# Turning queries and keys in 32x32 squares on VectorE instead of on TensorE

### What does this kernel compute?

```python
q_d = q.reshape(B, H, Sd, 4, D).mean(axis=3)        # Sd = 144; k_d, v_d alike
out_d = sm_attn(q_d, k_d, v_d)                      # softmax(scale * q k^T) v, scale = 1 / sqrt(64)
out_up = np.repeat(out_d, 4, axis=2)
mask = np.abs(pos[:, None] - pos[None, :]) < 4
scores = np.where(mask, scale * np.matmul(q, k.transpose(0, 1, 3, 2)), -1e9)
attn = softmax(scores)
x = out_up + np.matmul(attn, v)                     # -> 2304 x 512
h = x @ w_in                                        # 512 x 2048
x = (np.maximum(h, 0) + alpha * np.minimum(h, 0)) @ w_out
xn = x / sqrt(mean(x * x) + 1e-6) * rms_g
g = xn @ w_gate                                     # 512 x 1536
out = (g * sigmoid(g) * (xn @ w_val)) @ w_out2
```

### What does the change do?

In all groups (a half of a batch with its heads) but the first, the A steps are replaced by two: T turns the keys of a pair, Q its queries. Keys and queries are loaded so that each square of 32 positions by 32 columns lies on 32 partitions, in runs of 32 elements (128 bytes), four loads instead of two for a tile; one VectorE transpose then turns all squares of a tile, from SBUF to SBUF. ScalarE's copies out of the banks fall away, and the scale that the query copy applied goes into the exponentials. The first pair of each group is turned near the end of the block before (T in slot 27, Q in 29), the others in slots 4, 10, 16 and 5, 11, 17; A stood in slots 0 and 1, 6 and 7, and so on.

```diff
-    FILLS = (3, 1)
+    FILLS, SQ = 3, 32
...
-    SLOTS_OF_A = ((0, 0, 1), (6, 6, 7), (12, 12, 13), (18, 18, 19)), ((0,), (6,), (12,), (18,))
-    IN_SLOT = "BDCAFPE"
+    SLOT_OF_T, SLOT_OF_Q = (27, 4, 10, 16), (29, 5, 11, 17)
+    IN_SLOT = "BDCTQFPE"
...
-        q_tok = sb("q_tok", [PR, 2, 3, 2, D], f32, part1)
-        k_tok = sb("k_tok", [PR, 6, 2, D], f32, part1)
+        q_sq = sb("q_sq", [P, 2, HALF], f32, part1)
+        k_sq = sb("k_sq", [P, S], f32, part1)
...
         steps = [{s: [] for s in range(2 * C1)} for h in range(2)]
+        ahead = [{s: [] for s in range(2 * C1)} for h in range(2)]
         for h in range(2):
             for kind in IN_SLOT:
                 for p in range(G):
+                    if kind in "TQ":
+                        if kind == "Q" or h == 0:
+                            (steps if p else ahead)[h][(SLOT_OF_T if kind == "T" else SLOT_OF_Q)[p]].append((kind, p, 0))
+                        continue
...
         def load_k(eng, b, p, heads=(0, 1)):
...
+            else:
+                eng.wait_ge(s_kt, G * b + p - G + BEGUN)
+                for e in heads:
+                    load_squares(eng, k_sq[:, :], e, kf[bass.ds(n0 + e, 1), :, :], s_k_in)
+
+        def load_squares(eng, dst, e, src, sem_in):
+            for j in range(D // SQ):
+                at = D * e + SQ * j
+                eng.dma_start(dst[at:at + SQ, :].rearrange("p (k c) -> p k c", c=SQ),
+                              src[:, :, SQ * j:SQ * j + SQ].rearrange("n (k r) c -> r (n k) c", r=SQ)
+                              ).then_inc(sem_in, 16)
...
             def load_q(b, h, p):
...
+                    else:
+                        load_squares(sp, q_sq[:, p % 2, :], e, src, s_q_in[p % 2])
...
             def after_step(b, h, kind, p, j, more):
-                if kind == "A" and j == 0:
+                if kind == "Q":
                     if p + 2 < G:
                         load_q(b, h, p + 2)
...
-                if kind == "A" and j == 2 and p + 1 < G:
-                    load_k(sp, b, p + 1)
-                    load_v4(b, p + 1)
+                if kind == "T":
+                    if p + 1 < G:
+                        load_k(sp, b, p + 1)
+                        load_v4(b, p + 1)
+                    elif more:
+                        load_k(sp, b + 1, 0)
...
                 if kind == "P":
                     drained(act, b, h, "B", p)
                     act.activation(sm[:, :, LOCAL:SCORES], sm[:, :, LOCAL:SCORES], ACT.Exp,
-                                   scale=1.0 / FACTOR ** 2).then_inc(s_expd, 1)
+                                   scale=SCALE / FACTOR ** 2).then_inc(s_expd, 1)
                 if kind == "E":
                     act.wait_ge(s_max, n + 1)
-                    act.activation(sm[:, :, 0:LOCAL], sm[:, :, 0:LOCAL], ACT.Exp).then_inc(s_exp, 1)
+                    act.activation(sm[:, :, 0:LOCAL], sm[:, :, 0:LOCAL], ACT.Exp, scale=SCALE).then_inc(s_exp, 1)
...
-                if kind == "A" and j == FILLS[h] - 1:
+                if kind == "T":
+                    m = G * b + p
+                    dve.wait_ge(s_k_in, 64 * m - 64 * (G - 1))
+                    dve.wait_ge(s_filled["B"], n - G + 1)
+                    dve.transpose(kT[:, p, :], k_sq[:, :]).then_inc(s_kt, 1)
+                    dve.wait_ge(s_kt, m - G + 1 + BEGUN)
+                if kind == "Q":
+                    dve.wait_ge(s_q_in[p % 2], 64 * (G * b + G // 2 * h + p // 2) - 64 * (G // 2 - 1))
+                    dve.wait_ge(s_filled["B"], n - 1)
+                    dve.transpose(qT[:, p % 2, :], q_sq[:, p % 2, :]).then_inc(s_qt, 1)
+                    dve.wait_ge(s_qt, n - G + 1)
+                if kind == "A" and j == FILLS - 1:
                     drained(dve, b, h, kind, p, j)
-                    if h == 0:
-                        dve.tensor_reduce(kd[:, p, :], kT[:, p, :].rearrange("p (s r) -> p s r", r=FACTOR),
-                                          axis=AX.X, op=ALU.add).then_inc(s_kd, 1)
+                if kind == "T" or kind == "A" and j == FILLS - 1:
+                    dve.tensor_reduce(kd[:, p, :], kT[:, p, :].rearrange("p (s r) -> p s r", r=FACTOR),
+                                      axis=AX.X, op=ALU.add).then_inc(s_kd, 1)
+                if kind == "Q" or kind == "A" and j == FILLS - 1:
                     dve.tensor_reduce(qd[:, p % 2, 0:SDH], qT[:, p % 2, :].rearrange("p (s r) -> p s r", r=FACTOR),
                                       axis=AX.X, op=ALU.add).then_inc(s_qd, 1)
...
+            def first_mlp(b, half, group, then=None, start=False, last=False):
+                if start:
+                    attention(*group, "Q", 0, 0)
                 for c in range(C1):
-                    run_steps(group, 2 * c)
+                    run_steps(group, then, 2 * c)
                     chunk_leaky(b, half, c)
-                    run_steps(group, 2 * c + 1)
+                    run_steps(group, then, 2 * c + 1)
```

More of the change, by code:

```diff
@@ L236, in attention_into_two_mlps_kernel @@
         s_drained = {kind: sem(f"s_drained_{kind}") for kind in "ABCD"}
+        s_kt = sem("s_kt")
+        s_qt = sem("s_qt")
         s_kd = sem("s_kd")
@@ L340, in parts_of @@
         def parts_of(h, kind):
-            return FILLS[h] if kind == "A" else 1
+            return FILLS if kind == "A" else 1
         def in_banks(order, ring):
@@ L368, in attention_into_two_mlps_kernel @@
                 for p in range(G):
-                    at = (SLOTS_OF_A[h][p] if kind == "A" else SLOT_OF_D[p:p + 1] if kind == "D"
-                          else [SLOT_OF_B[p] + s for s in SLOTS_AFTER_B[kind]])
+                    if kind in "TQ":
+                        if kind == "Q" or h == 0:
+                            (steps if p else ahead)[h][(SLOT_OF_T if kind == "T" else SLOT_OF_Q)[p]].append((kind, p, 0))
+                        continue
+                    at = SLOT_OF_D[p:p + 1] if kind == "D" else [SLOT_OF_B[p] + s for s in SLOTS_AFTER_B[kind]]
                     for j, slot in enumerate(at):
@@ L412, in step_count @@
         def step_count(b, h, kind, p, j):
-            if kind == "A":
-                return sum(FILLS) * G * b + (FILLS[0] * p + j if h == 0 else FILLS[0] * G + FILLS[1] * p + j) + 1
-            return unit(b, h, p) + 1
+            return (FILLS * p + j if kind == "A" else unit(b, h, p)) + 1
         def filled(eng, b, h, kind, p, j=0):
@@ L430, in load_k @@
             n0 = H * b + 2 * p
[L431 to L437, removed]
+            if is_first(b, 0):
+                for e in heads:
+                    eng.dma_start(k_tok_first[:, p, :, e, :], kf[bass.ds(n0 + e, 1), :, :]
+                                  .rearrange("n (r p) d -> p (n r) d", r=6)).then_inc(s_k_first[p], 16)
+            else:
+                eng.wait_ge(s_kt, G * b + p - G + BEGUN)
+                for e in heads:
+                    load_squares(eng, k_sq[:, :], e, kf[bass.ds(n0 + e, 1), :, :], s_k_in)
[5 more added lines that the diff above has]
+                              ).then_inc(sem_in, 16)
         BEGUN = 16
-        begun = [s_xlo, s_neg, s_g, s_glo, s_g_used, s_h, s_acc_act, s_acc_dve, s_x2_out]
+        begun = [s_kt, s_xlo, s_neg, s_g, s_glo, s_g_used, s_h, s_acc_act, s_acc_dve, s_x2_out]
         block = ctx.enter_context(nc.Block())
@@ L465, in load_q @@
                 n0 = H * b + 2 * p
[L466 to L470, removed]
+                if not is_first(b, h) and not (isinstance(b, int) and b == 0 and p < 2):
+                    sp.wait_ge(s_qt, unit(b, h, p) - G - 1)
                 for e in range(2):
-                    sp.dma_start(dst[:, :, e, :], qf[bass.ds(n0 + e, 1), h * HALF:(h + 1) * HALF, :]
-                                 .rearrange("n (r p) d -> p (n r) d", r=3)).then_inc(sem_in, 16)
+                    src = qf[bass.ds(n0 + e, 1), h * HALF:(h + 1) * HALF, :]
+                    if is_first(b, h):
+                        sp.dma_start(q_tok_first[:, p, :, e, :], src.rearrange("n (r p) d -> p (n r) d", r=3)
+                                     ).then_inc(s_q_first[p], 16)
+                    else:
+                        load_squares(sp, q_sq[:, p % 2, :], e, src, s_q_in[p % 2])
             def load_v4(b, p):
@@ L567, in after_step, with block1 @@
                         load_v(b + 1, 0, p + 2 - G)
-            def block1(b, half, group, more=True, pieces=False):
+            def block1(b, half, group, then=None, more=True, pieces=False):
                 for s in range(2 * C1):
@@ L573, in block1 @@
                         store_block1(*((b, 0) if half else (b - 1, 1)))
[L574 to L579, removed]
+                    if pieces and s == 0:
+                        after_step(*group, "Q", 0, 0, more)
+                        load_k(sp, 1, 0)
+                    for step in steps[group[1]][s]:
+                        after_step(*group, *step, more)
+                    if group[1] == 1 and s == SLOT_OF_T[0] and more:
```

(51 more changed lines are left out.)

### What did one profiled run look like?

How to read it: one execution, slowest core, us unless ns; L and a number is a source line. 1 busy time by engine, 2 the same in 40 slices (tenths; PEclk the granted TensorE clock), 3 DMA queues, 4 the chain that set the end, 5 groups by cost and what they waited for, 6 DMA issues and landing times.

```text
span 979.2 us, 19296 instructions
## 1 busy us (share of the span) xinstructions
PE 949.6 (97%) x6991; PEld 901.4 (92%) x6991; DVE 719.9 (74%) x1147; ACT 493.3 (50%) x1023; POOL 276.1 (28%) x299
## 2 busy tenths in 40 slices
PE   8889999999999999999999899999999999999998
PEld 7888999998999999999999899997999998999997
DVE  5887776675865767757647877888977898876665
ACT  6666544444445445444455566445556445544441
POOL 3666310001300012000033745246353264323300
PEclk9999999999999999999999999999999999999999
DMA  8931311103201023120022142222522221422201
GB/s 171 263 106 41 99 38 26 44 10 90 76 20 50 13 51 85 38 57 8 14 98 60 48 148 65 65 65 65 173 86 65 74 80 52 144 81 86 67 22 65
DMA packets 126033, 71.27 MB, mean 73 GB/s; under 512 B 61668, under 2 KB 115448, under 8 KB 125944
## 3 DMA queue, kind: packets, MB, share of 16 engines
q1 hardware_dynamic: 121800, 69.02, 24.6%
q10 hardware_dynamic: 4144, 1.03, 0.7%
HBM read 60.60 MB, written 9.44 MB: 72 GB/s over the span
## 4 chain that ended last, share of the span: by engine, by line
PE 81%; DVE 9%; issue 4%; ACT 3%; DMA 1%; POOL 1%; SPq 0%; DVEq 0%; ACTq 0%
PE banks L1506 23%; PE banks L1453 18%; PE banks L1439 17%; PE banks L1563 14%; PE banks L1420 2%; DVE pos L1140 2%; PE banks L1404 2%; PE banks L1396 1%; PE banks L1382 1%; PE banks L1391 1%; PE banks L1408 1%; PE banks L1425 1%; DVE tops_front L1175 1%; DVE g1lo L1147 1%; PE banks L1533 1%
## 5 line engine op out<-in xcount | busy, mean ns | idle before, releaser
L1563 PE MATMUL banks<-wo,g 128*128 128x512 f32 x648 | 156.3, 393 | 3.4 <-DVE yacc L1234 3.4
L1506 PE MATMUL banks<-tops_front,wst 128*128 128x384 f32 x864 | 153.7, 335 | 1.4 <-ACT snap L901 1.4
L1506 PEld LDWEIGHTS banks<-tops_front,wst 128*128 128x128 f32 x864 | 149.9, 188 | 2.3 <-ACT snap L901 2.3
L1563 PEld LDWEIGHTS banks<-wo,g 128*128 128x128 f32 x648 | 120.2, 188 | 30.4 <-DVE yacc L1234 7.0
L1453 PE MATMUL banks<-g1hi,W_front 128*128 128x288 f32 x640 | 145.1, 303 | 0.0
L1439 PE MATMUL banks<-xhi,W_front 128*128 128x288 f32 x640 | 142.8, 300 | 0.0
L1140 DVE SCALAR_TENSOR_TENSOR pos<-neg,coef,pos 128x288 f32<-128x288 f32 x128 | 79.5, 621 | 83.9 <-ACT neg L841 83.8
L1506 PE MATMUL banks<-tops_back,wst 128*128 128x384 f32 x648 | 118.8, 336 | 0.0
L1506 PEld LDWEIGHTS banks<-tops_back,wst 128*128 128x128 f32 x648 | 114.0, 188 | 2.8
L840 ACT ACTIVATE pos<-banks 128x288 f32<-128x288 f32 x128 | 52.2, 408 | 127.0 <-PE banks L1439 126.7
L1453 PEld LDWEIGHTS banks<-g1hi,W_front 128*128 128x128 f32 x640 | 106.8, 188 | 2.3 <-issue 0.2
(11 more groups left out here) (158 smaller groups left out, 1887.7 us busy)
## 6 DMA issues: line engine op xcount, KB each, us to landing
wst_raw<-in_moe_w_gate_dram SPq DMA_DIRECT2D x36, 256.0 KB, 3.4
wst_raw<-in_moe_w_val_dram SPq DMA_DIRECT2D x36, 256.0 KB, 4.3
wo_raw<-in_moe_w_out_dram SPq DMA_DIRECT2D x36, 256.0 KB, 4.6
x_scratch<-xbuf SPq DMA_DIRECT2D x8, 576.0 KB, 3.7
xn<-x_scratch SPq DMA_DIRECT2D x3, 1536.0 KB, 7.2
out_dram<-yacc SPq DMA_DIRECT2D x18, 256.0 KB, 2.0
vwin<-in_v_dram SPq DMA_DIRECT2D x90, 51.0 KB
W_raw<-in_moe_w_in_dram SPq DMA_DIRECT2D x16, 256.0 KB, 5.8
```

Of the source, the lines that this page charges most:

```text
L1506: last = pe.matmul(bank[:, 0:TH], w, x, start=starts and t + j == 0, stop=(t == 1 and j == 2), skip_group_check=not starts)
L1563: last = pe.matmul(y_b[r % 2][:, :], g, wo[n % 2][:, c, w, :], start=(c == 0 and j == 0), stop=(c == 1 and j == 2))
```

### How fast was the old version?

| what | value |
|---|---|
| time, median of 3 runs (lowest to highest) | 982.47 us (982.14 to 985.79) |
| profiled execution: time, span | 981.07 us, 979.2 us |
| TensorE granted clock | 1.0 of full speed (2.4 GHz) |
| busy of the span: TensorE, VectorE, ScalarE, GpSimd | 949.6 (97%), 719.9 (74%), 493.3 (50%), 276.1 us (28%) |
| chain that ended last: TensorE, VectorE, ScalarE, DMA | 81%, 9%, 3%, 1% |
| 188 to 246 us (58 us): TensorE, VectorE, ScalarE busy | 56.09, 36.76, 26.39 us |
| 240 to 257 us (17 us): TensorE, VectorE, ScalarE busy | 16.41, 14.29, 7.93 us |
| all DMA packets; under 512 B | 126033; 61668 |
| from issue to landing, median: a key load, a query load (two issues for each tile) | 2.8 us, 2.1 us |

### What was predicted before the run?

TensorE, busy for 97% of the span, was taken to set the time: 982.5 - 11.5 (transposes) - 2 (waits at block starts) + 2.5 (VectorE's turns) = 971.5 us, range 965 to 979.

### Faster or slower?

The edit saved 1.1% of the run time.

| kernel | median us (lowest to highest) | ratio to the kernel before, 95% interval |
|---|---|---|
| before | 982.89 (979.41 to 987.37, 6 runs) | 1 |
| after | 971.54 (969.54 to 976.45, 6 runs) | 0.9887 (0.9867 to 0.9908) |

The change makes the kernel 1.1% faster, 11 us.

What follows compares the result with a forecast made beforehand.

Steps and rivals of the forecast that it cites:

- Transposes, 11.5 us: TensorE's queue: 84 query and 72 key token transposes leave, 52 groups of three at 0.22 us, saving 11.5 us.
- Waits at the block's start, 2 us: TensorE at a block's start: the 0.59 us wait before the first scores goes, about 2 us over some seven blocks.
- VectorE, 2.5 us back: VectorE's queue: turning 28 query and 12 key tiles adds 21.5 us of work, of which 2.5 us lengthens the kernel.
- Loads, nothing: Key loads in 128-byte runs: packets double, but even twice 2.8 us fits the six slots between key turns; nothing added.
- The way to a slower end: Key turns: four loads in a row take four times 2.8 us, VectorE stands, costing 24 us: 990 us; slower, chance 0.08.

### Why was the prediction right in its total and wrong in its parts?

The prediction was 971.5 us, and 971.54 us was measured. It took off 11.5 us for the transposes leaving TensorE and 2 us for waits at the blocks' starts, and put back 2.5 us for VectorE. The runs give 5.9, 7.5 and 2.3 us for these three. That the wrong parts add up to the right total, to a tenth of a microsecond, is luck. What was right is the mechanism in outline: TensorE's queue sets the time, and VectorE takes the turns over at little cost.

**The main cause.** The 11 us come from two parts of about the same size. One is the room in TensorE's queue: with VectorE's turns in place, putting the 156 transposes back cost 5.9 us, and cutting 104 of them from the kernel before, with its order unchanged, gained 5.9 us (3.5 to 8.2). The other is the new order together with what fell away beside it: a kernel with the new slots and loads, but with the transposes back on TensorE and only a rest of the turns on VectorE, was 7.5 us (4.7 to 10.1) faster than the kernel before. With the turns at full length and the transposes back it was 2.3 us less, which isn't clear of noise: 7.5 - 2.3 + 5.9 = 11.1 us. Runs whose mean granted clock was 1.0 say the same with less spread, on average 981.3 us before (8 runs), 976.1 us for the kernel with the new order and the transposes back (3), 970.4 us for the change (3), so 5.2 and 5.7 us.

**Transposes, 11.5 us.** The price of one was a little too low: read from the distance of starts it was 0.073 us, and the blocks that fill queries only, which fell from 63.55 to 62.51 us for 12 of them, give 0.087. So 156 are worth up to 13.5 us. What failed is that the prediction let all of this reach the end. In the query blocks it does: with the transposes back they took 63.53 us again. In a block that fills keys too, VectorE has scores, sums and now turns to do, and TensorE waits for it at the turning of the probabilities. There 36 transposes, 3.1 us of queue, left each block, and in the profiled execution the three became only 0.99, 1.35 and 1.17 us shorter. Of the 9.4 us together, 3.5 came out as time and 2.9 went into longer waits (3.4 us before, 6.2 after). About 3.1 us more went into two stretches in which TensorE's granted clock was 0.50 of full speed (1.2 GHz), as an estimate from their cost of 1.5 to 1.6 us each; the kernel before had none. The block in front of them, in which VectorE and ScalarE also split the weights, gained 0.41 us for its 12 transposes (70.89 to 70.48 us from its first matmul), with one more such stretch in it.

**Waits at the block's start, 2 us.** The prediction counted one idle time of 0.59 us before the first scores and took some seven blocks. In the trace only three blocks have it, 0.59, 0.59 and 0.78 us, which is 2 us all the same, and it went away. What the sum lacked is the rest of the 7.5 us. Part of it is that the waits at the probabilities also fell: with the work of both engines about as before, the key blocks had 0.2 us of waits in place of 3.4, and the block in front of them 3.7 us at the probabilities in place of 5.5. That VectorE's queue begins a block with less in it would explain this, but wasn't shown. Turning the first pair in its own block again cost 3.1 us of the change's gain, not clear of noise by the time but seen in the query blocks, which lost 2.5 us together. Two things fell away in every kernel with the new slots and weren't tried by themselves: 52 copies on ScalarE, and the fills' turns in the two banks that scores and probabilities also use. TensorE's timeline of the kernel before shows no wait for one of these copies from 35 us on. Their share of the second part, and that of the other pairs' new slots, stays open.

**VectorE, 2.5 us back.** The durations were right (21.5 us forecast, 22.3 measured). The cost fits: cutting the turns to 32 columns, which took 14.3 of the 22.3 us away, gave back 0.8 us, and with the transposes put back 2.3 us, neither of them clear of noise. That this is small depends on how much there is: with each turn done twice the kernel took 984.74 us, by the ratios 12 us more, with nothing of it in the query blocks, and with TensorE's clock lower in all 12 runs (0.984 to 0.993).

**Loads, nothing.** Right. The way to a slower end was that four key loads in a row would take four times 2.8 us. Half as large, each landed 2.1 us after its issue (median), they overlapped, and no turn waited for one.

### What carries over to other kernels?

Price work that leaves the limiting engine block by block: in the blocks where TensorE had no waits at all, 12 transposes were worth 1.04 us, taken off or put back, and where another engine followed closely, the end came forward by about a third of the price. When a step is moved to a second engine, ask where in that engine's queue it stands: with the first pair's turns in the first slots of a block, and not near the end of the block before, each query block took 0.8 to 0.9 us more. And to learn what a bundled change is worth, put the removed work back as a dummy: here that showed that about half of the gain was not the removed work, but the new order and what fell away with it. When the parts of a sum turn out wrong and the sum right, keep the measured parts.

### What did the hardware show?

TensorE's granted clock fell to 0.50 (1.2 GHz) behind short waits in an otherwise full queue. In the changed kernel it fell right after waits of 1.22 us (at 34.0 us) and 2.17 us (at 122.8), and 1.5 us after one of 1.55 us (at 382.2), each time for 3.4 us. It didn't fall after others of the same size, 1.74 us at 253.3 and 1.78 us at 55.2, nor after three of 1.8 us in the kernel before. With the turns done twice it fell after waits of 2.23 and 2.77 us, but not after the longest, of 2.96 us at 131.37, so the length of a wait alone doesn't decide it; all 12 runs of that kernel had a mean clock under 0.994. As an estimate from the differences of key blocks with and without one, a stretch cost 1.5 to 1.6 us, so a wait of that length can cost as much again, in some runs. The clock's row of the page, in 40 slices, shows nothing of it; windows of three microseconds do.

The same bytes in half as long runs: queue 1 had 31,232 packets more and took 26.4% of 970.7 us in place of 24.6% of 979.2 us on 16 engines, which is about 8 ns for each added packet. The Trainium skill, "DMA: Bandwidth & Descriptors", section "Why small descriptors are slow (HBM only)", names a fixed overhead for each packet. The growth agrees in kind, and here it was hidden behind other work.
